# Reordering ScalarE's roots, inverses and gate copy at the head of a delta-attention and expert kernel

## The edit

Five edits. ScalarE takes `root_of(1)` behind the two chunk copies of block 7 and not ahead of them. It places the first six inverses before `take_gate`, where it copied the gate first. TensorE waits for the gate's copy no longer ahead of the dummies, but at `products_of_keys(2, 0)`, the first later writer of that PSUM bank that the wait protects. `KEEP_BUSY` is 31 where it was 26, so that one dummy of 192 columns is left of six (the one of 256 columns stays). The six early pieces of 1024 weight columns are loaded in two halves, one with each chunk of the pair, and `round_weights` waits for both.

```diff
--- before.py
+++ after.py
@@ -60,7 +60,7 @@
 
 
 PREPARED = 8
-KEEP_BUSY = 26
+KEEP_BUSY = 31
 EARLY_BLOCKS = 4
 WIDE_BLOCKS = 8
 GATE_WITH = {7: (0, 1), 8: (2, 3, 4), 9: (5, 6, 7), 10: (8, 9, 10, 11), 11: (12, 13, 14, 15)}
@@ -333,11 +333,13 @@
                     sp.dma_start(xt_dram.rearrange("(p h d) t -> h d p t", h=2, d=DH)[h, :, :, at:at + C], yT[n % 2][heads(h)]
                                  ).then_inc(outputs_stored[n % 2], 16)
 
-            def load_weights(i):
+            def load_weights(i, h=0):
 
                 at, to = W_CUTS[i], piece_of(w_raw, raw_half(i), i)
                 if at < WI_COLS:
-                    given = w_io[:, at:W_CUTS[i + 1]]
+                    half_way = (W_CUTS[i + 1] - at) // 2
+                    at += h * half_way
+                    to, given = to[:, h * half_way:(h + 1) * half_way], w_io[:, at:at + half_way]
                 else:
                     to = to.rearrange("p (f d) -> p f d", d=DG)[:, :, 0:D]
                     at = WI_COLS + (at - WI_COLS) // DG * D
@@ -414,8 +416,11 @@
                             load_k(n + K_DEEP)
                     if n + DEEP < NIT:
                         load_v(n + DEEP)
-                    for i in pieces[n % 2:n % 2 + 1]:
-                        load_weights(i)
+                    if len(pieces) == 1 and pieces[0] < W_EARLY:
+                        load_weights(pieces[0], n % 2)
+                    else:
+                        for i in pieces[n % 2:n % 2 + 1]:
+                            load_weights(i)
                 for i in pieces[2:]:
                     load_weights(i)
                 if m == PAIRS - 2:
@@ -570,6 +575,8 @@
                 elif n < 2:
                     pe.wait_ge(grams_taken, (2 * n + c) * 2)
                 else:
+                    if n == 2 and c == 0:
+                        pe.wait_ge(gate_taken, 1)
 
                     pe.wait_ge(masked, (2 * n + c) * 2)
                 for j in range(QP // 2):
@@ -668,7 +675,6 @@
                 gate_work(i)
             pe.wait_ge(blocks_taken, copies_before(NIT // 2))
             gate_columns(FT1 - 1)
-            pe.wait_ge(gate_taken, 1)
             for j in range(KEEP_BUSY, BLK):
                 pe.wait_ge(row_done[0], j)
                 keep_clock(192)
@@ -791,7 +797,7 @@
                                      ).then_inc(yT_ready, 1)
 
             def round_weights(i):
-                act.wait_ge(w_loaded[i], 16)
+                act.wait_ge(w_loaded[i], 32 if i < W_EARLY else 16)
                 if i == 0:
                     act.wait_ge(from_lanes, NSET)
                     for p in range(2):
@@ -843,17 +849,17 @@
                     root_of(0)
                 if EARLY_BLOCKS <= i < WIDE_BLOCKS:
                     take_products((i - EARLY_BLOCKS) // 2, i % 2)
+                for f in chunks_with(i):
+                    take_turned(f)
                 if i == WIDE_BLOCKS - 1:
                     root_of(1)
-                for f in chunks_with(i):
-                    take_turned(f)
-            take_gate()
             act.wait_ge(cleared, len(by_pool))
             for n in range(2):
                 for r in (0, 2):
                     place(n, r)
             for r in (1, 3):
                 place(0, r)
+            take_gate()
             take_solved(0, 0)
             for m in range(PAIRS + 1):
                 a, b = 2 * m, 2 * m + 1
```

## What the kernel has to compute

```python
# q, k, v: [4, 8, 768, 48]; beta: [4, 8, 768]
k_n = k / (np.linalg.norm(k, axis=-1, keepdims=True) + 1e-06)
for t in range(S):                                  # per batch and head
    y[:, :, t] = einsum('bhd,bhde->bhe', q[:, :, t], state)
    v_old = einsum('bhde,bhd->bhe', state, k_n[:, :, t])
    state += beta_t * outer(k_n[:, :, t], v[:, :, t] - v_old)
x = y as [3072, 384]
x = elu(x @ w_in) @ w_out                           # 384 -> 2048 -> 384
logits = x @ w_gate + log1p(exp(x @ w_noise)) * noise
out = sum over the top 2 of 8 experts of softmax weight * (relu(x @ w1[e]) @ w2[e])   # 384 -> 1024 -> 384
```

## The kernel as it stood

| | |
|---|---|
| time before, median of 3 | 1160.15 us (1159.55 to 1161.24) |
| the profiled execution's own time | 1161.79 us |
| its span in the profile | 1159.8 us |
| TensorE busy (matmul) | 1118.3 us, 96% |
| VectorE busy | 641.7 us, 55% |
| ScalarE busy | 471.9 us, 41% |
| GpSimd busy | 365.1 us, 31% |
| mean granted TensorE clock | 0.997 |

### Its profile

The page is one execution under the profiler, slowest core; times in us unless marked ns, Lnnn a source line. Parts: engine busy times, 40 slices in busy tenths (PEclk is TensorE's granted clock), DMA queues, the critical chain, the costliest instruction groups (busy, mean ns, idle before and its releaser), DMA issues.

```text
span 1159.8 us, 28066 instructions
## 1 busy us (share of the span) xinstructions
PE 1118.3 (96%) x11054; PEld 1072.3 (92%) x11054; DVE 641.7 (55%) x1552; ACT 471.9 (41%) x1068; POOL 365.1 (31%) x386
## 2 busy tenths in 40 slices
PE   6799999999999999999999999999999999999996
PEld 5687787878999999999999999999999999999995
DVE  7968778753464656565564657523434343434432
ACT  5336666873333333334334344323333333333331
POOL 6888993550002102020202102322323232222233
PEclk9999999999999999999999999999999999999998
DMA  8455666557995111010101012472424243434221
GB/s 173 125 135 123 171 159 147 150 138 269 379 354 170 41 42 42 20 42 20 42 20 42 34 32 89 168 231 85 156 88 156 92 148 103 139 102 137 62 68 53
DMA packets 83015, 137.63 MB, mean 119 GB/s; under 512 B 11082, under 2 KB 70450, under 8 KB 81882
## 3 DMA queue, kind: packets, MB, share of 16 engines
q1 hardware_dynamic: 68906, 88.37, 26.6%
q0 software_dynamic: 12992, 28.75, 7.8%
q10 hardware_dynamic: 1008, 18.97, 4.3%
HBM read 82.35 MB, written 53.77 MB: 117 GB/s over the span
## 4 chain that ended last, share of the span: by engine, by line
PE 75%; DVE 1%; issue 0%; ACT 0%; POOL 0%; ACTq 0%; POOLq 0%
PE ps_x L1493 18%; PE ps_x L1583 18%; PE ps_h L1482 18%; PE ps_h L1561 17%; PE ps_r L1541 2%; PE ps_r L1532 2%; DVE hg L1901 0%; ACT hg L1691 0%; POOL out_dram L1448 0%; DVE w_parts L1864 0%; PE ps_r L1600 0%; DVE x_raw L1894 0%; PE ps_r L1510 0%; ACT yT_d L1709 0%; PE ps_r L1508 0%
## 5 line engine op out<-in xcount | busy, mean ns | idle before, releaser
L1583 PE MATMUL ps_x<-hg,w_parts 128*128 128x400 f32 x1152 | 230.2, 346 | 0.0
L1493 PE MATMUL ps_x<-w_parts,hg 128*128 128x400 f32 x1152 | 229.6, 345 | 0.0
L1482 PE MATMUL ps_h<-xg,w_parts 128*128 128x384 f32 x1152 | 222.3, 338 | 0.0
L1561 PE MATMUL ps_h<-xg,w_parts 128*128 128x400 f32 x1116 | 220.6, 345 | 1.1 <-DVE w_parts L1864 1.1
L1493 PEld LDWEIGHTS ps_x<-w_parts,hg 128*128 128x128 f32 x1152 | 209.6, 188 | 0.0
L1901 DVE SCALAR_TENSOR_TENSOR hg<-ps_h,hg 128x400 fp32r<-128x400 f32 x128 | 73.6, 575 | 243.1 <-ACT hg L1691 240.2
L1482 PEld LDWEIGHTS ps_h<-xg,w_parts 128*128 128x128 f32 x1152 | 204.0, 188 | 2.5 <-DVE elu_parts L1758 2.5
L1561 PEld LDWEIGHTS ps_h<-xg,w_parts 128*128 128x128 f32 x1116 | 202.6, 188 | 4.0 <-issue 3.1
L1583 PEld LDWEIGHTS ps_x<-hg,w_parts 128*128 128x128 f32 x1152 | 206.0, 188 | 0.0
L1428 POOL DMA_INDIRECT xs_scratch<-x,rows_now x48 | 49.6, 1033 | 393.8 <-DVE rows_now L1838 293.8
L1691 ACT ACTIVATE hg<-ps_h 128x400 fp32r<-128x400 f32 x128 | 64.7, 505 | 254.7 <-PE ps_h L1561 252.8
(11 more groups left out here) (179 smaller groups left out, 1325.7 us busy)
## 6 DMA issues: line engine op xcount, KB each, us to landing
xs_scratch<-pads SPq DMA_DIRECT2D x2, 5502.0 KB, 42.7
x_rows<-xs_scratch SPq DMA_DIRECT2D x17, 614.1 KB
kqT<-in_kqT_dram SPq DMA_DIRECT2D x48, 192.0 KB, 4.1
carried<-in_w_dram ACTq DMA_DIRECT2D x3, 3072.0 KB
w_raw<-in_w_dram ACTq DMA_DIRECT2D x3, 3072.0 KB
xs_scratch<-pads SPq DMA_DIRECT2D x6, 1375.5 KB, 17.0
out_dram<-pads SPq DMA_DIRECT2D x1, 4800.0 KB, 30.1
xs_scratch<-pads SPq DMA_DIRECT2D x6, 786.0 KB
```

What stands on the lines that cost most here:

```text
L1482: mm = nc.tensor.matmul(ps_h[f % 2][:, 0:TB], wi[:, 1 - a, k, f * P:(f + 1) * P], xr[:, b, k, :], start=(i == 0), stop=(i == len(passes) - 1))
L1493: mm = nc.tensor.matmul(ps_x[t][:, 0:DG], act_r[:, f % RING, a, t * P:(t + 1) * P], wo[:, b, f, :], start=(f == 0 and i == 0), stop=(f == ...
L1561: mm = nc.tensor.matmul(ps_h[f % 2][:, 0:TR], w1, xg[:, b, k, :], start=(m == 0), stop=(m == len(passes) - 1))
L1583: mm = nc.tensor.matmul(ps_y[k][:, 0:TR], w2r[i][:, a, s, k * P:(k + 1) * P], hg[:, s % RING, b, :], start=(s == 0 and m == 0), stop=(s == ...
```

## Measured

The edit hardly moved the run time (-0.43%).

The changed kernel takes 1156.47 us (median of 12 runs, 1153.60 to 1159.74) against 1161.53 us for the kernel before (12 runs beside them, 1158.89 to 1165.12). The ratio is 0.9957, with a 95% interval of 0.9945 to 0.9968: 5.1 us faster, and the interval is 3.7 to 6.4 us of 1161.5. The profiled execution of the changed kernel has a span of 1154.9 us, 4.9 us under the 1159.8 of before.

What follows compares the result with a forecast made beforehand. The prediction took the TensorE and ScalarE chain ahead of the first solve as the bound: 2.7 + 0.4 + 3.4 = 6.5 us, less 0.2 for stalls and value scaling; 1160.15 - 6.3 = 1153.85, predicted as 1153.9 us, range 1152.0 to 1157.2.

Steps and rivals of the forecast that it cites:

- the mechanism: Ahead of the first solve, TensorE sets the pace with ScalarE in a chain of transposes and copies; shortening it gains 6.5 us.
- Dummies: TensorE ahead of the first solve: five of six 192-column dummies go, 960/1408 of 5.06 us, 3.45 us saved.
- the wait for the gate copy: TensorE ahead of the dummies: its 0.47 us of waiting goes, entered in the sum as 0.4 us.
- The root: ScalarE ahead of TensorE's second transposes: two chunk copies before the root start them near 33.85, not 36.54; 2.7 us saved.
- the risk it named: First pair: fewer dummies let the granted clock fall from 1.0, some 10 us at half speed, about 1163; slower chance 0.04.
- VectorE had room: VectorE before its first residual: 8.78 us idle, more than the gain, so it does not take the gain back.
- Loading the weights in halves: Weight loads: halves only spread traffic and were given no gain.
- The order of inverses and gate copy: ScalarE before the first solve: the inverses, 2.59 us, move in front of the gate copy; neither holds the solve.
- What was subtracted for stalls, 0.2 us,: Taken off the gain for instruction stalls in the chain that old idle time hid, and for GpSimd's value scaling: 0.2 us.

## Review

### Why the prediction was right, and which terms were off

The forecast was 1153.9 us, 6.3 below the 1160.15 known then, faster with a chance of 0.89, in a range of 1152.0 to 1157.2. Measured were 1156.47 us, and 5.1 us less than the kernel before beside it, which itself read 1161.53. The direction and the mechanism were right; the gain was over-stated by 1.2 us.

**The main cause of the gain** is the shorter chain of TensorE and ScalarE ahead of the first solve: fewer dummies (matmuls whose result nobody reads) and less waiting for ScalarE. In the mean of three traces each (the kernel before twice and with halved loads; the changed one twice and with whole loads) the first solve moved from 78.98 to 73.94 us, by 5.0 us. Of that the twelve pairs of chunks behind it give back about half a microsecond (the clock, below), and behind the pairs all six traces are the same to 0.15 us (892.6 to 892.75 us to the end of the span).

**Dummies and the wait for the gate copy: 3.4 + 0.4 us forecast, 3.4 found together.** I count from TensorE's transposes of the second chunk of `w_out` ("the second transposes") to the first solve. Five traces with all dummies and the gate copy in front took 42.05 us in the mean, five with fewer dummies and the inverses in front 38.61. The wait was sized about right: from the second transposes to the first dummy the traces with the gate copy in front have 37.37 us in the mean, those with the inverses in front 36.84. The dummies were over-sized: the forecast took 960/1408 of their 5.06 us by columns, 3.45 us, but from the first dummy to the solve it was 4.97 to 4.99 us with all and 1.77 to 1.79 with two left, so the ten matmuls that went cost 3.2 us. In two of six traces with all dummies the clock rose while they ran, and they cost only 4.10 and 4.38 us; there still less was saved. With the five dummies alone taken out the kernel was 1.9 us faster (interval -0.1 to 3.8); with the inverses placed first alone, 1.5 us (0 to 2.8), of which the trace shows the 0.47 us of waiting gone.

**The root: 2.7 us forecast, 1.7 in the mean.** This is the step that was mis-sized most. ScalarE takes a square root for VectorE's norms, and the chunk copy that stood behind it held TensorE's second transposes. The forecast took the idle time before them, 3.55 us, from a single trace and moved the second transposes back to the first ones. But that idle time is the difference of two chains: TensorE's, which began the first transposes anywhere from 32.1 to 34.3 us, and that of VectorE's norms, on which the root waits. With the root in front the second transposes began 0.78 us behind the root, at 36.5 to 37.1 us in five traces and 35.6 in one, and did not follow TensorE's first ones step by step: with those at 32.1 and at 34.3 us they began at 36.5 and at 36.8. These six traces leave 2.9, 1.7, 1.0, 1.0, 1.8 and 1.8 us above the 1.55 us that the new order always takes, 1.67 in the mean; the one from which the forecast was made was the largest. When 1.4 us of matmuls were put ahead of the first transposes in the kernel before, the second ones still began at 36.6 us and the time did not rise (ratio 0.9992, 0.9977 to 1.0008). The root moved alone gave 2.8 us (1.3 to 4.4), and with the root put back in the changed kernel 3.3 us of the gain were left (0.9 to 5.6), so the timings agree with 1.7 us and do not fix it closer.

**The clock: the forecast read it wrongly, and the risk it named took another form.** It took the granted clock for 1.0 throughout before, from a column that shows 1.00, and named as the way to a slower kernel that the clock might fall in the first pair, at a price of some 10 us. TensorE in fact ran at its slower pace from the start to about 80 us: the 128x32 weight loads took 170 ns in the first solve and 110 behind it. What fewer dummies change is how far into the first pair that slow pace reaches. With two left, the first pair took 12.5 us in the mean and not 12.0, so about 0.5 us was paid back; without any, 13.0 and 16.0 us, and these two kernels took 0.9948 and 0.9962 of the kernel before where those with two dummies had 0.9941 to 0.9964, so no gain is shown for taking out the rest. The sum by these terms is 1.7 + 3.4 - 0.5 = 4.6 us, between the 5.1 and the 4.2 us of the changed kernel's two comparisons (0.9957 and 0.9964 of the kernel before). The forecast left this payback out. Of the 1.7 us between the forecast's 6.3 and this 4.6, 1.0 is the root, 0.4 the dummies and 0.5 the clock, less the 0.2 that it had taken off for stalls. These misses all went one way, and only the width of the range held them.

**What was rightly given nothing.** VectorE had room: 8.78 us of idle time before its first residual became 2.59. Loading the weights in halves was given nothing, and the two tests contradict each other in sign (alone 1.6 us faster; taken back out of the changed kernel, 1.9 us faster), so nothing is shown for it. The order of inverses and gate copy was said not to hold the solve, and the run with only the dummies changed confirms it: there the solve followed the dummies at once.

**What was subtracted for stalls, 0.2 us,** stood for a term that scatters by far more: TensorE's idle times without a releaser sum to between 1.0 and 6.9 us over the pairs, run by run. Their cause stays open. They and the 2 us of the head are the parts seen to differ between traces of one kernel, whose runs lie 6 us apart, and they make parts worth 1 or 2 us hard to time one by one.

### What to carry to other kernels

An idle time that ends when another engine delivers is a difference of two chains: price its removal by the scatter of both, from several traces, and not by the one value in the profile at hand. Price a dummy by the step from one to the next and not by its share of the columns. Check TensorE's clock by the duration of one instruction form early and late, since the column of the granted clock can show 1.00 where it isn't, and count a dummy's price together with what the matmuls behind it lose when the clock rises later. When the run-to-run scatter exceeds the effect, cut the traces at milestones: the parts ahead of the first solve were readable to a few tenths where the timing had 2 us.

### What the runs showed of the hardware

- TensorE's weight load of 128x32 took 170 ns until the switch, which came at 74.8 to 84.7 us, and 110 ns from there, and one of 128x128 went from 337 to 189 ns, while the granted clock read 1.00; the records of the clock begin only with the switch. It stayed slow through the 37 us of the gate's chain in which the profile had it over 95% busy with small matmuls (35.4 of the 37.1 us from 36.6 to 73.7 us in the kernel before).
- In one of fourteen traces the clock fell again, to 0.59 and 0.56 in two stretches of 2 us at 94 to 98 us, after a stretch in which TensorE was busy 1.31 of 2.00 us (in the changed kernel with the root put back).
- TensorE stood still in the middle of groups of like matmuls for 0.2 to 1.9 us at a time, at other places in each run, without a releaser in the profile.
- The head of the same instructions ended anywhere from 32.1 to 34.3 us.
- A VectorE step on 128x64 took 0.22 us in four traces and 0.24 to 0.84 in ten, and in those ten it ended 0.07 to 0.08 us behind the end of a GpSimd instruction. The cause was not tested.
